# Head of a fused attention and two-MLP kernel: second query tile transposed behind the first scores, one pair of v's block rows summed by TensorE, second slot's means copied by VectorE

## What was changed

TensorE sums one of the three pairs with two matmuls on the unadded rows, ahead of the scores of tile 1, where nine matmuls on the identity stood. VectorE adds two pairs instead of three. TensorE transposes the queries of tile 1 behind the scores of tile 0, no longer ahead of them. Slot 1 of the values gets its means from slot 0 by a VectorE copy ahead of the first normalisation, no longer from ScalarE.

```diff
             def block_sums(m):
                 if m == 0:
                     pe.wait_ge(ind_done, 1)
-                pe.wait_ge(v_paired, m + 1)
+                    pe.wait_ge(v_rows_in, 16)
+                    nc.tensor.matmul(TX[WIN:KEYS, :], ind[:, 0, :], v_rows[:, :, 0:D], start=True, stop=False)
+                    nc.tensor.matmul(TX[WIN:KEYS, :], ind[:, 0, :], v_rows[:, :, D:2 * D], start=False, stop=False)
+                    return
+                pe.wait_ge(v_paired, m)
                 last = nc.tensor.matmul(TX[WIN:KEYS, :], ind[:, m, :], v_rows[:, :, 2 * m * D:(2 * m + 1) * D],
-                                        start=m == 0, stop=m == ROWS // 2 - 1)
+                                        start=False, stop=m == ROWS // 2 - 1)
...
-                    pe.wait_ge(means_act, min(T + 1, 2) if T < TPB else 4)
-                    if 2 <= T < TPB:
-                        pe.wait_ge(means_dve, 1)
+                    pe.wait_ge(means_act, 1 if T < TPB else 3)
+                    if 1 <= T < TPB:
+                        pe.wait_ge(means_dve, min(T, 2))
...
             transpose_q(0)
+            scores_in_place()
             transpose_q(1)
-            scores_in_place()
-            keep_clock_up(9)
+            block_sums(0)
             scores(1)
             transpose_probs(0, 0)
-            block_sums(0)
             block_sums(1)
...
                 exp(T, 1)
-                if T == 1:
-                    means(vw_early[:, 1], TX).then_inc(means_act, 1)
                 copy_probs(T, 0)
...
-                for m in range(ROWS // 2):
+                for m in range(1, ROWS // 2):
                     nc.vector.tensor_tensor(rows[:, m, 0], rows[:, m, 0], rows[:, m, 1], ALU.add).then_inc(v_paired, 1)
...
-            def repeat_means():
+            def repeat_means(slot):
                 dve.wait_ge(means_act, 1)
-                nc.vector.tensor_copy(vw_early[WIN:KEYS, 2, :, :, 0:D],
+                nc.vector.tensor_copy(vw_early[WIN:KEYS, slot, :, :, 0:D],
                                       vw_early[WIN:KEYS, 0, :, :, 0:D]).then_inc(means_dve, 1)
...
                 if T == 1:
                     shift(2, 0)
                     shift(2, 1)
+                    repeat_means(1)
...
                 normalise(T - 1)
                 if T == 1:
-                    repeat_means()
+                    repeat_means(2)
```

More of the change, by code:

```diff
@@ L879, in transpose_x @@
                 else:
-                    pe.wait_ge(means_act, 2)
+                    pe.wait_ge(means_act, 1)
                 for c in range(KC):
```

## What the kernel has to compute

```python
def _attn_ref(q, k, v):                       # q, k, v: 2 x 8 x 768 x 64, float32
    block, window = (32, 16)
    k_sum = k.reshape(B, H, nb, block, D).max(axis=3)
    v_sum = v.reshape(B, H, nb, block, D).mean(axis=3)        # 24 block means
    scores_l = np.where(mask_l, scale * q @ k.T, -1e9)        # |i - j| < 16
    scores_s = scale * q @ k_sum.T + np.log(block)
    a = softmax(concatenate([scores_l, scores_s]))
    return a @ concatenate([v, v_sum], axis=2)

x = attention(q, k, v).transpose(0, 2, 1, 3).reshape(1536, 512)
xn = x / sqrt(mean(x * x) + 1e-6) * rms_g
g = xn @ w_gate                               # 512 x 1536
x = (g * sigmoid(g) * (xn @ w_val)) @ w_out   # 1536 x 512
h = x @ w_in                                  # 512 x 2048
return (h - tanh(h)) @ w_out2                 # 2048 x 512
```

## Where the time went without the edit

| | before |
|---|---|
| time, median of 3 (lowest to highest) | 620.76 us (620.57 to 621.41) |
| the profiled execution's own time, and its span | 620.71 us, 618.6 us |
| TensorE busy in the span | 608.7 us (98%) |
| VectorE, ScalarE, GpSimd busy | 421.4, 322.8, 170.3 us |
| TensorE busy, 12 to 15 us / 15 to 18 / 18 to 24 / 24 to 30 | 2.40 of 3, 3.00 of 3, 5.78 of 6, 5.76 of 6 us |
| TensorE busy, 30 to 36 / 36 to 42 / 42 to 48 | 5.05, 5.07, 5.56 of 6 us |
| granted TensorE clock in each of these stretches | 1.00 |

### Profiler output for the unedited kernel

The page is one execution under the profiler, slowest core; times in us unless marked ns, Lnnn a source line. Parts: engine busy times, 40 slices in busy tenths (PEclk is TensorE's granted clock), DMA queues, the critical chain, the costliest instruction groups (busy, mean ns, idle before and its releaser), DMA issues.

```text
span 618.6 us, 10871 instructions
## 1 busy us (share of the span) xinstructions
PE 608.7 (98%) x3990; PEld 568.6 (92%) x3990; DVE 421.4 (68%) x844; ACT 322.8 (52%) x621; POOL 170.3 (28%) x223
## 2 busy tenths in 40 slices
PE   7989999999999999999999999999999999999997
PEld 6779999999999998898888899999999989888886
DVE  3877766665633669877776789998544586666643
ACT  5676554435434436655555577776333375555542
POOL 4765321211110322222220745561200222222200
PEclk9999999999999999999999999999999999999999
DMA  8999831332211302222221432224123032222102
GB/s 253 196 250 215 157 83 36 95 95 44 78 52 52 93 16 87 69 69 68 69 69 34 133 108 69 69 68 132 40 76 94 1 101 70 68 69 69 34 2 102
DMA packets 96187, 53.91 MB, mean 87 GB/s; under 512 B 33736, under 2 KB 90312, under 8 KB 95944
## 3 DMA queue, kind: packets, MB, share of 16 engines
q1 hardware_dynamic: 95704, 52.44, 32.4%
q10 hardware_dynamic: 432, 0.79, 0.3%
HBM read 50.07 MB, written 3.15 MB: 86 GB/s over the span
## 4 chain that ended last, share of the span: by engine, by line
PE 92%; DVE 2%; ACT 2%; DMA 1%; issue 1%; POOL 1%; SPq 0%; DVEq 0%; POOLq 0%; ACTq 0%
PE bank L886 11%; PE bank L888 11%; PE bank L887 11%; PE bank L944 11%; PE bank L946 11%; PE bank L948 11%; PE bank L1053 7%; PE bank L1052 7%; PE bank L1051 7%; PE bank L848 1%; PE bank L870 1%; PE bank L818 1%; DMA k_rows<-in_k_dram 1%; PE bank L754 1%; PE bank L882 1%
## 5 line engine op out<-in xcount | busy, mean ns | idle before, releaser
L1737 DVE TENSOR_TENSOR h_lo<-pd,h_hi 128x384 fp32r<-128x384 f32 x112 | 70.6, 632 | 28.1 <-ACT h_hi L1458 13.9
L1053 PE MATMUL bank<-y_hi,h_lo 128*128 128x512 f32 x192 | 76.0, 396 | 0.0
L1052 PE MATMUL bank<-y_lo,h_hi 128*128 128x512 f32 x192 | 75.8, 395 | 0.0
L1051 PE MATMUL bank<-y_hi,h_hi 128*128 128x512 f32 x192 | 74.8, 390 | 0.0
L707 POOL TENSOR_TENSOR ws_raw<-x_raw 128x256 f32<-128x256 f32 x16 | 12.1, 754 | 208.3 <-PE bank L948 127.5
L886 PE MATMUL bank<-h_hi,z_hi 128*128 128x384 f32 x192 | 64.5, 336 | 0.0
L887 PE MATMUL bank<-h_lo,z_hi 128*128 128x384 f32 x192 | 64.2, 334 | 0.0
L888 PE MATMUL bank<-h_hi,z_lo 128*128 128x384 f32 x192 | 64.2, 334 | 0.0
L1312 ACT CAST h_hi<-pd 128x384 fp32r<-128x384 f32 x48 | 24.7, 515 | 48.9 <-DVE pd L1767 36.9
L1442 ACT COPY part<-bank 128x384 f32<-128x384 f32 x48 | 23.0, 478 | 43.8 <-PE bank L948 42.7
L1952 DVE TENSOR_TENSOR total<-part,bank 128x384 f32<-128x384 f32 x48 | 26.4, 553 | 24.8 <-ACT part L1442 18.1
(11 more groups left out here) (216 smaller groups left out, 1705.9 us busy)
## 6 DMA issues: line engine op xcount, KB each, us to landing
x_raw<-in_moe_w_in_dram SPq DMA_DIRECT2D x32, 256.0 KB, 3.5
y_raw<-in_moe_w_out_dram SPq DMA_DIRECT2D x32, 256.0 KB, 2.8
x_raw<-in_moe_w_gate_dram SPq DMA_DIRECT2D x24, 256.0 KB, 3.2
y_raw<-in_moe_w_val_dram SPq DMA_DIRECT2D x24, 256.0 KB, 3.3
z_raw<-in_moe_w_out_dram SPq DMA_DIRECT2D x16, 384.0 KB, 3.5
k_rows<-in_k_dram SPq DMA_DIRECT2D x8, 384.0 KB, 5.8
qn<-in_q_dram SPq DMA_DIRECT2D x12, 256.0 KB, 6.8
vw_early<-in_v_dram SPq DMA_DIRECT2D x12, 192.0 KB, 6.1
```

Of the source, the lines that this page charges most:

```text
L1051: nc.tensor.matmul(AB[t][:], a_hi, w_hi, start=begins, stop=False, skip_group_check=True)
L1052: nc.tensor.matmul(AB[t][:], a_hi, w_lo, start=False, stop=False, skip_group_check=True)
L1053: last = nc.tensor.matmul(AB[t][:], a_lo, w_hi, start=False, stop=ends, skip_group_check=True)
L1737: nc.vector.tensor_tensor(dst, full, high.bitcast(f32), ALU.subtract).then_inc(done, 1)
```

## A guess before measuring

The prediction took TensorE to bound the head. The copy's 0.69 us delay against a 0.3 us early gain gave 0.4 us net, so 620.76 became about 621.1 us, range 620.2 to 621.9.

## Measured

About level: a run takes 0.25% more time than it did.

| | before | after |
|---|---|---|
| time, median of 15 each (lowest to highest) | 620.76 us (620.09 to 621.66) | 622.38 us (620.22 to 624.39) |
| ratio to before, 95% interval | | 1.0025 (1.0016 to 1.0033) |
| the profiled execution's own time, its span | 620.71, 618.6 us | 622.49, 620.5 us |
| mean granted clock of the profiled execution | 1.000 | 0.997 |

The change makes the kernel 0.25% slower, some 1.6 us, and the times spread over 4.2 us where they spread over 1.6. Each run also lists the mean granted TensorE clock over the whole span. Nine of the fifteen runs after have 0.997 or less, and their median is 622.49 us. The other six have 0.999 or 1.000, and their median is 621.03 us.

A forecast was written before the change was run, and what follows sets the result against it.

The forecast's parts named there:

- the sum of the head at full clock: Head up to the projections: 0.69 us later against 0.3 earlier, 0.4 net on 620.76, about 621.1 us.
- the rival: TensorE from 15 to 18 us: granted clock halves, 3.00 us of work doubles, 623.8 us; slower by over 0.2%: 0.08.
- The early gain: First half of the head: second transpose of probabilities begins at about 20.3, not 20.6; 0.3 us gained to first values product.
- The block sum that is gone behind them: Behind tile 1's scores: one block sum (0.95 us) gone, but the second probabilities transpose waits for ScalarE's exponential, ending at 20.15.
- The copy: Second half, right ahead of VectorE's normalisation: costs 0.69 us, so tile 1's product and TensorE's packed chain come that much later.
- ScalarE's freed 1.02 us: Second half: ScalarE loses 1.02 us of scaling, but tile 1's product waited for VectorE's normalisation (idle 0.24), not for ScalarE.
- the delay would be passed on undiminished: Behind tile 1's product: 0.4 us net delay, with no slack to absorb it before the projections.

## Looking back

### Why the prediction was wrong

**The main cause.** The kernel is slower because moving the second query transposes behind the first scores takes some 0.6 us of work out of a wait of TensorE near 12 us. TensorE idles 1.1 to 1.4 us on end there, where it idled 0.75, and afterwards the granted clock often falls from 1.00 to 0.50, for 3.4 or 6.8 us. Nine of the fifteen runs after had such a fall by their mean clock (0.997 or less), with a median of 622.49 us against 621.03 us for the other six. As more than half of the runs fell, the median of all is that of a run with a fall. The move of these transposes alone, on the kernel before and with its nine filler matmuls on the identity kept, gave 622.38 us (ratio 1.0029, 1.0016 to 1.0042) and a fall in 6 of 11 runs. Five filler matmuls in the idle stretch of the changed kernel gave 621.02 us and no fall in 11 runs, two gave 621.06 us and one fall in 12. With the transposes put back in the changed kernel, its block sums on TensorE and its VectorE copy kept, it took 621.35 us and fell in 4 of 12 runs: fewer, but by 12 runs not clearly fewer, and more than in the kernel before (2 of 67). So the missing fillers, or the wait for `v_rows` that the block sums bring, probably add a smaller share, which no run isolates.

**The step that failed.** The forecast was 621.1 us, within 0.2% of before, with 8% for anything slower. It had worked out the sum of the head at full clock and named the fall of the clock, by the longer idle stretch near 12 us and the missing fillers, as the strongest way to be wrong, but put its cost in the sum at nothing. That was the error: the median of all runs is 1.35 us above that of the runs without it. The rows before had 1.00 in every stretch, but there TensorE did not wait that long at this place, and they said nothing of what happens when it does. The price given for the rival, 3.0 us, lies between the two sizes measured. The shorter fall held the two block sums from their start to the scores of tile 1 at 3.39 us where 1.83 is full speed, 1.6 us. The longer one took from the first scores to the first product with the values from 10.31 to 13.47 us, 3.2 us. The missing fillers were the weaker reason: with the fillers replaced by block sums and the old order of transposes the kernel took 619.63 us, with a mean clock of 0.997 or less in 1 of 12 runs without the copy, and in the 4 of 12 above with it.

The Trainium skill, "TensorE: Matmul & The Clock Gate", section "Part 1: The HAM clock gate", says that TensorE's clock is gated by how busy it has recently been, between two levels, and that the monitor runs freely, so that the same kernel has more or fewer slow matmuls from run to run. The traces agree as far as they go: 1.00 and 0.50 are the levels seen, and the same program had its fall at about 12.4 us in one profile, at about 14.7 us in another, and in six runs of fifteen not at all or too short to show in a mean of three digits.

**The early gain had the right sign and was too small.** The forecast gave 0.3 us between the start and the first product with the values. At full clock the stretch from the first query transposes to that product is 12.62 us before, and 12.01 us with the new order and the sums on TensorE, a gain of 0.6 us. The forecast had the scores of tile 1 start 0.2 us later, and they started 0.03 us earlier (5.94 us after the first transposes, not 5.97), because the first scores gained 0.2 us and not 0.1 at most. The block sum that is gone behind them was worth 0.58 us, where the forecast had 0.5 left of it. A wait was missing as well, and it works the other way: the sums of unadded rows start only when `v_rows` has landed. Where TensorE idled 1.13 us for that, in the changed kernel with five fillers, the same stretch took 13.21 us, 0.6 more than before, at full clock. No row on when this load lands was shown with the prediction.

**The copy was on the path, and under-sized.** The forecast gave 0.69 us, the duration of the same copy elsewhere, for a copy put ahead of the first normalisation. Tile 1's product came 3.77 or 3.78 us after the first one in every kernel with that copy, and 2.84 to 2.87 us in every kernel without, 0.93 us more. The copy itself took 0.78 us, and it also starts only when the last shift is done, where the normalisation's first instruction overlapped with it (it now starts 0.93 us after the last shift's last instruction, where the two started together). The copy alone on the kernel before gave 621.50 us (1.0019, 1.0010 to 1.0029). That ScalarE's freed 1.02 us would buy nothing was right.

**The sum at full clock was near, in part by luck.** 0.93 lost and 0.6 gained are 0.3 us net where 0.4 was forecast, and the six runs of the changed kernel without a low mean clock have a median of 621.03 us. But both terms were too small by 0.2 to 0.3 us, and these errors cancel. That the delay would be passed on undiminished was right: tile 1's product to the first projection took 16.02 to 16.06 us in all profiles.

**What the change hid.** Its parts have opposite signs: block sums on TensorE in place of fillers gain 1.1 us (619.63 us, 0.9981, 0.9970 to 0.9992, faster than both kernels), the copy loses 1.0 us, and the reordering alone loses 1.9 us, most of it by the clock. Added up, that is a loss of 1.8 us, against the 1.6 measured.

### What to carry to other kernels

Count a longer idle stretch of TensorE as a risk to what runs after it and not only as its own length: ask which short instruction stood in the gap before it is moved out, and read the granted clock in stretches of a microsecond, since the page's slices can hide a fall of several. Give such a fall real weight when the change widens a gap, look at every run's mean clock and not only at one profile, and split the parts of a change before judging it. A copy put ahead of an instruction on the chain costs its duration and the overlap it breaks; and work moved ahead of a load's arrival inherits the wait for it.

### What the runs showed of the hardware

- The fall is a matter of chance from run to run of the same program. With one idle stretch of 1.1 to 1.4 us near 12 us, 22 of 38 runs had a mean clock of 0.997 or less; with one of about 0.75 us and fillers later, 3 of 76; with one of about 0.75 us and block sums in place of these fillers, 5 of 24; with 0.6 or 1.3 us of filler matmuls in the stretch, 1 of 35.
- The clock need not fall in the idle stretch. In one profile after it still was 1.00 for 2.5 us of scores and transposes behind it and fell at about 14.7 us, while TensorE waited 0.21 us for `v_rows`; in two profiles of kernels with the old order and the block sums it also began in that wait. In the other profile after it fell with the first scores, at 12.4 us. Fillers issued later did not prevent it: nine took 3.90 us where they otherwise take 2.27.
- It comes in two sizes. The clock stood at 0.50 for 3.4 us in four profiles and for 6.8 us in one. In the two profiles after these falls cost 1.6 and 3.2 us and go with mean clocks of 0.997 and 0.995.
